# Attention and two feed-forward layers: probabilities transposed in half-height blocks, two rounds per tile

**Profile.** One profiled execution on the slowest core, in us unless ns is written; L12 is line 12 of the kernel. 1 busy time (PEld: TensorE's weight loads), 2 busy tenths in 40 slices (PEclk: granted clock), 3 DMA queues, 4 the chain that ended last, 5 costly groups with the idle time before them and its releaser, 6 DMA issues.

```text
span 1397.9 us, 26075 instructions
## 1 busy us (share of the span) xinstructions
PE 1345.6 (96%) x8336; PEld 1275.7 (91%) x8336; DVE 964.2 (69%) x2004; ACT 806.3 (58%) x1665; POOL 583.7 (42%) x594
## 2 busy tenths in 40 slices
PE   6999999999999998799999999999999999999998
PEld 5999999999999997789999999998899999999997
DVE  5888888888888886798676777789534343433433
ACT  6989999899998896555343444455423232222322
POOL 5777777777777763672111111157311111111110
PEclk9999999999999999999999999999999999999999
DMA  3111111112111110330000000033000000000000
GB/s 119 52 51 51 51 51 53 57 51 58 52 51 51 51 47 1 106 98 23 1 0 0 0 0 0 0 91 109 28 1 23 1 23 0 23 0 23 0 23 23
DMA packets 52329, 50.34 MB, mean 36 GB/s; under 512 B 2880, under 2 KB 37696, under 8 KB 52288
## 3 DMA queue, kind: packets, MB, share of 16 engines
q1 hardware_dynamic: 52288, 49.82, 12.6%
HBM read 45.09 MB, written 4.72 MB: 36 GB/s over the span
## 4 chain that ended last, share of the span: by engine, by line
PE 49%; DVE 8%; POOL 1%; issue 1%; ACT 0%; POOLq 0%; DVEq 0%
PE y_ps L843 25%; PE h_ps L820 25%; DVE act_out L1011 3%; DVE act_out L1018 2%; POOL arg L793 1%; DVE act_out L1004 1%; DVE arg L993 1%; DVE act_out L1026 1%; ACT w_in_hi L955 0%; DVE x_lo L986 0%; POOL w_out_lo L778 0%; ACT L914 0%; DVE g_lo L1036 0%; POOL w_in_lo L778 0%; DVE stage L886 0%
## 5 line engine op out<-in xcount | busy, mean ns | idle before, releaser
L820 PE MATMUL h_ps<-x_hi,w_in_hi 128*128 128x384 f32 x768 | 259.1, 337 | 5.0 <-DVE x_lo L986 5.0
L820 PE MATMUL h_ps<-x_hi,w_in_lo 128*128 128x384 f32 x768 | 258.9, 337 | 0.0
L820 PE MATMUL h_ps<-x_lo,w_in_hi 128*128 128x384 f32 x768 | 258.4, 337 | 0.0
L367 POOL TENSOR_SCALAR probs<-probs,exp_inv 128x1152 f32<-128x1152 f32 x144 | 178.1, 1237 | 159.9 <-DVE exp_inv L561 159.9
L928 ACT ACTIVATE g_hi<-act_out 128x384 fp32r<-128x384 f32 x192 | 100.8, 525 | 245.4 <-DVE act_out L1026 204.8
L569 DVE TENSOR_SCALAR_CACHE_REDUCE probs<-score_ps 128x1152 f32<-128x1152 f32 x144 | 195.5, 1358 | 61.0 <-PE score_ps L398 57.8
L578 DVE TENSOR_TENSOR probs_lo<-ring_ps,probs_hi 128x384 fp32r<-128x384 f32 x432 | 223.3, 549 | 13.5 <-ACT probs_hi L479 10.7
L998 DVE TENSOR_SCALAR arg<-h_ps 128x384 f32<-128x384 f32 x96 | 53.5, 558 | 235.8 <-PE h_ps L820 235.8
L479 ACT ACTIVATE probs_hi<-ring_ps 128x384 fp32r<-128x384 f32 x432 | 192.2, 501 | 34.6 <-PE ring_ps L412 31.9
L412 PE MATMUL ring_ps<-ident,probs 128*128 128x128 f32 x1296 | 189.0, 280 | 13.5 <-POOL probs L367 10.1
L398 PE MATMUL score_ps<-k_t,q_t 128*128 128x384 f32 x960 | 193.2, 339 | 2.6 <-DVE probs L569 1.9
(11 more groups left out here) (69 smaller groups left out, 2747.1 us busy)
## 6 DMA issues: line engine op xcount, KB each, us to landing
k_raw<-in_k_dram SPq DMA_DIRECT2D x32, 288.0 KB, 2.8
q_raw<-in_q_dram SPq DMA_DIRECT2D x16, 576.0 KB, 4.4
v_raw<-in_v_dram SPq DMA_DIRECT2D x32, 288.0 KB, 2.8
stage<-in_moe_w_in_dram SPq DMA_DIRECT2D x32, 256.0 KB, 3.0
stage<-in_moe_w_out_dram SPq DMA_DIRECT2D x32, 256.0 KB, 2.6
out_dram<-stage SPq DMA_DIRECT2D x12, 192.0 KB, 2.1
out_dram<-stage SPq DMA_DIRECT2D x12, 128.0 KB, 2.3
out_dram<-stage SPq DMA_DIRECT2D x12, 64.0 KB, 1.8
```

Of the source, the lines that this page charges most:

```text
L367: nc.gpsimd.tensor_scalar(probs[:, r, :], probs[:, r, :], exp_inv[:, r:r + 1], 1.0, ALU.mult, ALU.mult).then_inc(probs_made, 1)
L820: last = nc.tensor.matmul(h_ps[:, j % HR, 0:TB], w_in[w][:, c, j * P:(j + 1) * P], x_split[x][:, c, :], start=(i == 0), stop=(i == len(ste ...
```

**Old kernel.**

- time, median of 2 executions: 1401.19 us (1401.08 to 1401.31)
- span of the profiled execution: 1397.9 us
- TensorE, matmul: busy 1345.6 us, 96%
- VectorE: busy 964.2 us, 69%
- ScalarE: busy 806.3 us, 58%
- GpSimd: busy 583.7 us, 42%
- probabilities turned (L412): 1296 matmuls, busy 189.0 us
- their copies (L479): 432, busy 192.2 us, mean 501 ns
- their subtractions (L578): 432, busy 223.3 us, mean 549 ns

**Reference program.**

```python
q_pool = q.reshape(B, H, S // 2, 2, D).mean(axis=3)      # B=4, H=8, S=1152, D=64
scores = scale * np.matmul(q_pool, k.transpose(0, 1, 3, 2))
attn = np.exp(scores - np.max(scores, axis=-1, keepdims=True))
attn = attn / (np.sum(attn, axis=-1, keepdims=True) + 1e-09)
out = np.matmul(attn, v)                                 # then (2304, 512)
h = x @ w_in;  x = (h * np.cos(h)) @ w_out               # layer 1, d_ff = 2048
h = x @ w_in2; x = elu(h) @ w_out2                       # layer 2
```

**Patch.** A tile's nine key blocks go through the ring in two rounds, of six and of three blocks, where there were three rounds of three. Each 128x128 block is transposed as two blocks of 64 queries: queries 0 to 63 on rows 0 to 63 of the array and into one bank, queries 64 to 127 on the other rows and into the next. A place of the ring is now a pair of banks, and there are two places where there were four; keys and queries use only the first bank of a place. TensorE also adds to a semaphore after its wait in each round of probabilities.

```diff
--- before.py
+++ after.py
@@ -42,8 +42,9 @@
     HALF = P // 2
     BANK = 512
     CH = S // 3
-    RB = 4
-    PR = KT // 3
+    RB = 2
+    PR = 2
+    KEYS_OF = ((0, 6), (6, KT))
     TPR = QT * PR
     NV = SQ // 2
     PREP = 3
@@ -89,6 +90,7 @@
 
     with top:
         pool_went_on = sem("pool_went_on")
+        pe_went_on = sem("pe_went_on")
 
         x_t = top.enter_context(nc.sbuf_tensor("x_t", [P, B, DC, SQ], f32))
         x_flat = x_t[:, :, :, :].rearrange("p b c s -> p (b c s)")
@@ -143,7 +145,7 @@
             probs_lo = sb("probs_lo", [P, KT, 2 * SQ], f32r)
             o_parts = sb("o_parts", [P, 2, NV])
             score_ps = ps("score_ps", [P, 3, BANK])
-            ring_ps = ps("ring_ps", [P, RB, BANK])
+            ring_ps = ps("ring_ps", [P, 2 * RB, BANK])
             o_ps = ps("o_ps", [P, BANK])
 
             ident_made = sem("ident_made")
@@ -229,6 +231,19 @@
                         at_least(engine, taken, pair * per_pair + n + 1)
                         return
 
+            def turned_ps(at, r):
+
+                begin, end = KEYS_OF[r]
+                bank = 2 * (at % RB)
+                both = ring_ps[:, bank:bank + 2, 0:(end - begin) * HALF]
+                return both.rearrange("p b (c q) -> p b c q", q=HALF)
+
+            def turned_keys(to, tile, r):
+
+                begin, end = KEYS_OF[r]
+                keys = to[:, begin:end, tile * P:(tile + 1) * P]
+                return keys.rearrange("p c (b q) -> p b c q", b=2)
+
             def phases(engine, slot):
 
                 for i in range(QT):
@@ -402,16 +417,20 @@
 
                 def turn(p, what, pair, n, at):
 
-                    bank = at % RB
+                    bank = 2 * (at % RB)
                     if what == "p":
                         if n % PR == 0:
                             pe.wait_ge(probs_made, pair * QT + n // PR + 1)
                         wait_ring(pe, p, at)
-                        for c in range(3):
-                            kt = 3 * (n % PR) + c
-                            last = nc.tensor.transpose(ring_ps[:, bank, c * P:(c + 1) * P],
-                                                       probs[:, (n // PR) % 3, kt * P:(kt + 1) * P],
-                                                       ident[:, :])
+                        pe.sem_inc(pe_went_on, 1)
+                        begin, end = KEYS_OF[n % PR]
+                        for kt in range(begin, end):
+                            for half in range(2):
+                                rows = slice(half * HALF, (half + 1) * HALF)
+                                c = (kt - begin) * HALF
+                                last = nc.tensor.transpose(ring_ps[:, bank + half, c:c + HALF],
+                                                           probs[rows, (n // PR) % 3, kt * P:(kt + 1) * P],
+                                                           ident[rows, rows])
                         last.then_inc(probs_turned, 1)
                         return
                     hd, r = n // PREP, n % PREP
@@ -476,8 +495,7 @@
 
                         at_least(act, o_made, 4 * (pair - 1) + (2 if tile == 0 else 4))
                     act.wait_ge(probs_turned, pair * TPR + n + 1)
-                    nc.scalar.activation(probs_hi[:, 3 * r:3 * r + 3, tile * P:(tile + 1) * P],
-                                         ring_ps[:, at % RB, 0:3 * P].rearrange("p (c q) -> p c q", c=3),
+                    nc.scalar.activation(turned_keys(probs_hi, tile, r), turned_ps(at, r),
                                          ACT.Copy).then_inc(probs_hi_made, 1)
 
                 def q_copy(pair, n, at):
@@ -487,7 +505,7 @@
 
                         at_least(act, scores_made, (pair - 1) * QT + (MIX + 1 if hd == 0 else QT))
                     act.wait_ge(q_turned, pair * 2 * PREP + n + 1)
-                    bank = ring_ps[:, at % RB, :]
+                    bank = ring_ps[:, 2 * (at % RB), :]
                     if r == 2:
                         cols = slice(hd * HALF, (hd + 1) * HALF)
                         to = q_t[:, :, MIX + hd, cols]
@@ -506,7 +524,7 @@
                         at_least(act, scores_made, (pair - 1) * QT + (MIX + 1 if hd == 0 else QT))
                     act.wait_ge(k_turned, pair * 2 * PREP + n + 1)
                     nc.scalar.activation(k_t[:, hd, r * 3 * P:(r + 1) * 3 * P],
-                                         ring_ps[:, at % RB, 0:3 * P], ACT.Copy).then_inc(k_ready, 1)
+                                         ring_ps[:, 2 * (at % RB), 0:3 * P], ACT.Copy).then_inc(k_ready, 1)
 
                 def exps(p, i):
 
@@ -574,10 +592,8 @@
 
                     tile, r = n // PR, n % PR
                     dve.wait_ge(probs_hi_made, pair * TPR + n + 1)
-                    where = (slice(None), slice(3 * r, 3 * r + 3), slice(tile * P, (tile + 1) * P))
-                    nc.vector.tensor_tensor(probs_lo[where],
-                                            ring_ps[:, at % RB, 0:3 * P].rearrange("p (c q) -> p c q", c=3),
-                                            probs_hi[where].bitcast(f32), ALU.subtract)\
+                    nc.vector.tensor_tensor(turned_keys(probs_lo, tile, r), turned_ps(at, r),
+                                            turned_keys(probs_hi, tile, r).bitcast(f32), ALU.subtract)\
                         .then_inc(probs_lo_made, 1)
 
                 def add_parts(p, hd, half):
```

**Outcome.** The edit cost 20.4% of the run time.

The changed kernel takes 1687.35 us (1686.17 to 1688.52, 2 runs) against 1401.19 us before: slower, ratio 1.2042 with a 95% interval of 1.2007 to 1.2077, or +286 us. From the page of the changed kernel: span, busy times, slices, and the groups of the probabilities' transpositions and of the scores (idle time before them and its main releaser stand last).

What follows compares the result with a forecast made beforehand. The prediction took TensorE, ScalarE and VectorE as all close to full during attention, with feed-forward untouched. To 1401 us it added 173 us of waits and subtracted 10 us of gains: 1564 us, range 1510 to 1605 us.

Steps and rivals of the forecast that it cites:

- The direction: Whole kernel: slower by over 2%, given a chance of 0.92; within 2% 0.05, faster by over 2% 0.03.
- The second round waits for the subtraction of the first, in the six slots of nine that also turn keys or queries: Attention, TensorE: with two places, p1 takes p0's place and cannot start until VectorE, after draining the scores, has read p0.
- That wait makes each of these slots 1.8 us longer, at full clock: Six slots of nine: next scores start near 316.5 instead of 314.56, 1.9 us later, counted as 1.8; +173 us over 16 pairs.
- Eighteen half-height transpositions take as long as nine full ones: TensorE, per tile: an estimate of about equal time, since each half-height one with 64 columns still loads 128 columns of weights.
- The other slots gain about 0.2 us each: The other 48 attention slots, which turn no keys or queries: each about 0.2 us shorter, -10 us in all.
- the instruction that ScalarE and VectorE are spared: Attention: one round per tile fewer spares ScalarE and VectorE one instruction's fixed cost, an estimated 0.1 us per slot each.
- The sum, 1401 + 173 - 10 = 1564 us: Whole kernel: time before, plus waits in six slots of 16 pairs, less gains in the other 48 slots; range 1510 to 1605.

**Why the prediction was wrong.**

The prediction said slower, at 1564 us in a range of 1510 to 1605 us; measured were 1687.35 us. The direction and the wait were right, and the clock was left out.

The main cause of the outcome is the ring of PSUM places, cut from four to two so that each round can have a pair of banks: TensorE waits for a place until VectorE's subtraction has read it, and in the changed kernel the clock falls with these pauses. Cutting the ring in the kernel before, with nothing else of the change, gave 1589.4 us, +189 us, all of it at a clock of 1.00. Of the changed kernel's +286 us, 186 us are left when its pauses are filled with transpositions that do no part of the work; the other 101 us went with the clock. The Trainium skill, in "TensorEngine Tiling (Array Packing)", section "Gotcha 1: PSUM Pressure", says that different row tiles write to different banks and that row tiling raises the pressure on PSUM; the change's pairs of banks are that price, though no run here put both halves into one bank.

- **The second round waits for the subtraction of the first, in the six slots of nine that also turn keys or queries: right.** TensorE waited 143.9 us for it in all, and in one slot, from 400.91 us on, it lasted 1.31 us.
- **That wait makes each of these slots 1.8 us longer, at full clock: right, a little low.** With the changed kernel's waits filled by extra transpositions, which held the clock at 0.99, these slots took 5.70 us against 3.71 us before, +2.0 us. Over 96 slots that is +191 us, where the sum had 173.
- **Eighteen half-height transpositions take as long as nine full ones: wrong.** At full clock eighteen were loaded in 0.64 us where nine full ones took 0.96 us. In the six slots TensorE waits after the first round, and what the gain is worth there was not measured.
- **The other slots gain about 0.2 us each: right in size, by luck.** With the pauses filled they took 3.56 us against 3.78 us. The only gain that the forecast named was the instruction that ScalarE and VectorE are spared, and that is little: over 144 slots ScalarE's copies fell from 192.2 to 182.4 us and VectorE's subtractions from 223.3 to 216.5 us, 0.07 and 0.05 us per slot. TensorE is busy nearly throughout these slots (3.49 of 3.49 us in one before, 3.31 of 3.31 us with the pauses filled), so what shortens them is TensorE's own work, its loads above all, which the forecast had at nothing. In the changed kernel the lower clock turned the gain into a loss (4.19 us).
- **The sum, 1401 + 173 - 10 = 1564 us: this step failed.** It took every duration from rows at a granted clock of 1.00 and had no term for the clock. With the pauses that it forecast itself the clock fell: to 0.83 from 60 to 580 us, with the load of a slot's score weights up from 1.02 to 1.85 us where it stood at the lower level. With the pauses filled by twelve extra transpositions in each of the six slots, the clock was 0.99 and the time 1586.01 us, so the clock cost 101 us. The other 186 us are the wait less the small gains, which the sum had as 163. Pauses alone do not settle it: in the kernel before with its ring cut to two TensorE waited 134.7 us for the subtraction and the clock stayed at 1.00. With the changed kernel's blocks made full-height it was 0.91 (1662.64 us), and with its half-height blocks in three rounds a tile 0.93 (1649.1 us). Why the clock falls in one and not in the other stays open; the semaphore increment after TensorE's wait, which the kernel at 1.00 lacks, was not tested alone.

Twelve transpositions in each pause were all that was added to the changed kernel, and its clock rose from 0.83 to 0.99. The Trainium skill, in "TensorE: Matmul & The Clock Gate", section "Part 4: PE-mode transpose", says that the full clock does not engage for transpose mode. The kernel with the filled pauses does not bear this out, and here the measurement decides.

What the change was worth without its waits stays open. With both rounds of keys or queries put ahead of the probabilities the changed kernel took 1488.31 us at a clock of 1.00, and TensorE still idled 108.0 us ahead of the transpositions, 66.9 us of it for GpSimd's scaled probabilities. A ring of four pairs was not tried; scores, ring and output fill all eight banks.

**What to carry to other kernels.**

When a change trades the number of buffers for their width, write the rounds of one slot down against the places and ask for each who must have read the place before it, and what that engine does first; here it was a subtraction behind a 1.36 us drain, with 1.0 us of TensorE's own work behind the wait. If the answer puts pauses into TensorE, give the sum a second term: its work in that stretch may run at a lower clock. It did in the changed kernel (0.83) and did not in the kernel before with two places (1.00). That term can be measured by filling the pauses with transpositions that do no part of the work, which separates it from the wait within one run.

**What the runs showed of the hardware.**

- In the changed kernel the granted clock fell to 0.50 early in the slice from 398 to 400 us, when TensorE had been busy under half of the time since 396 us, and it was still there from 400 to 404 us, with TensorE busy throughout. TensorE's busy share of a longer stretch did not tell two kernels apart: from 60 to 580 us it was 77% (402.89 of 520) at a clock of 1.00, in the kernel before with a ring of two, and the same 77% (399.65 of 520) at 0.91, with full-height blocks in two rounds. The same share is less work there (2632 recorded matmuls against 2878), as the lower clock keeps TensorE busy longer with each.
- Extra work made the kernel faster: 12 x 96 added transpositions, and 101 us less.
- Half-height blocks on the two halves of the rows are loaded faster than full ones per probability: 0.64 against 0.96 us for nine key blocks, 0.45 against 0.64 us for six. For three alone there was hardly a gain (0.29 against 0.31 us).
- At the same number of places the kernels with half-height blocks had the lower clock: 0.93 against 1.00 with three rounds, where the two also differ in the semaphore increment, and 0.83 against 0.91 with two, where they do not.
